# Zero matmuls beside attention's first steps, constants and four weight chunks moved into the first dense tile

## The chip, the cores and the metric

One Trainium2 chip, one core of it. The metric is the device time of one execution in microseconds (us); lower is better. An engine is named as the profile names it: PE (TensorE, matmuls), ACT (ScalarE), DVE (VectorE), POOL (GpSimd), SP (SyncE, which here only issues DMAs).

## What is computed

Attention over 4 x 8 heads of 576 positions, with two kinds of sparse mask, then a dense feed-forward layer, then a routed mixture of 8 experts in which a row may also skip the experts.

```python
def reference(q, k, v, w_in, w_out, w_skip, w_gate, w1, w2):   # cut to what matters
    s = q @ k^T / sqrt(64), kept where: heads 0..3: 0 <= i - j < 32
                                        heads 4..7: i >= j and i % 32 == j % 32
    x = concat_heads(softmax(s) @ v)                  # (2304, 512)
    h = x @ w_in                                      # 512 -> 2048
    x = (h * sigmoid(1.702 h)) @ w_out                # 2048 -> 512
    do = x @ w_skip > 0;  e = argmax(x @ w_gate);  g = softmax(x @ w_gate)[e]
    return where(do, x + g * (relu(x @ w1[e]) @ w2[e]), x)
```

## The kernel before

The program has three parts that follow each other on PE. **Attention alone**: the first six units of work (a unit is a pair of heads of one batch with two or three blocks of rows) run with nothing beside them. **Dense tiles beside attention**: the feed-forward layer takes nine tiles of 256 tokens; while the first few run, the remaining attention units run between their matmuls. **Routed tiles**: the experts, after the last dense tile.

Attention is written in steps, two for each unit (one for each head of the pair), and `STEPS_ALONE` = 15 of them stand ahead of the first dense tile, which is called tile 0. In a step, PE does `scores` (L1386, every second step: both heads of a unit), `context` (L1408, every second step, of an earlier unit) and `transpose_probs` (L1395, of the head two steps back). Between these, one head goes through four engines: DVE adds the mask and takes the negative maximum (L1034), ACT takes the exponential (L840), DVE inverts the row sum (L1044, L1046), POOL multiplies (`norm`, L693), PE transposes, ACT copies the transposed probabilities (L851), PE does the context and DVE copies it (`copy_ctx`, L1062). Every engine works through its own list in the order written; semaphores tie the lists together. There is no planner.

Weights come as chunks of 128 x 512 floats. SP loads one into one of four buffers, ACT rounds it (`w_hi`, L830) and DVE takes the remainder (`w_lo`, L1018); this frees the buffer. `CHUNKS` is the order and `chunks_at(step)` says which chunks ACT and DVE take in a step. Before, ten chunks are taken in steps 0 to 9, and the other 22 in tile 0: two in each of its first eight steps, one in the next six.

Dense tile `t` has 16 steps. In step `s` PE does `up(s)` (L1436, 12 matmuls of 256 columns into `ph`), the attention step, and `down(s-1)` (L1449, 6 matmuls of 512 columns into `px2`). Between the two, ACT takes a tanh (L907), DVE gates (L1174), ACT and DVE split the result into `g_hi` and `g_lo` (L910, L1183). In tile 0, `up` begins with the head pairs whose context came first and waits for `x_lo` twice: for the first two pairs and then for the other two, whose last context is computed in the last step of attention alone (ACT `x_hi` L866, DVE `x_lo` L1079).

POOL makes every constant of the program (masks, identity, index tables: L613 to L707) ahead of its first `norm`. DVE waits for `masks_made` ahead of its first mask. While attention is alone, the PSUM banks of the dense layer are free, so scores and transposes go to two banks in turn, and contexts too (`ctx_bank`: `pctx` and `px2[1]`).

Of the kernel before, what the change touches and what calls it, by code (L numbers as in the profile page):

```python
# [17 lines left out]
BF16 = mybir.dt.bfloat16  # L18
# [82 lines left out]
UALONE = 3 * (PAIRS // 2)  # L101
ALONE = 2 * UALONE

# [15 lines left out]
CHUNKS = [ch for group in UP_GROUPS[:-2] for ch in group]  # L119
LATE_UP = [ch for group in UP_GROUPS[-2:] for ch in group]  # L120
EARLY = len(CHUNKS) + 2
for f in range(FB):
    CHUNKS += [UPCH + f] + (LATE_UP[f - 2:f - 1] if f >= 2 else [])


def chunks_at(step):

    if step < EARLY:
        return range(step, step + 1)
    s = step - STEPS_ALONE  # L130
    if s < 0:
        return range(0)
    start = EARLY + s + min(s, len(LATE_UP))
    return range(min(start, NCH), min(start + (2 if s < len(LATE_UP) else 1), NCH))


assert sorted(CHUNKS) == list(range(NCH)) and EARLY < STEPS_ALONE
# [41 lines left out]
def program(nc, qT, kT, vw, wf, wg, we, out):  # L179
    ctx = ExitStack()  # L180
    with ctx:
# [58 lines left out]
        ffn = ExitStack()  # L240
        mask_first = sb("mask_first", [LQ, LWIN], to=ffn)
# [85 lines left out]
        masks_made = sem("masks_made")  # L327
        gate_w_in = sem("gate_w_in")
# [162 lines left out]
        def ctx_bank(m):  # L491
            return px2[1] if m < UALONE and m % 2 else pctx


        @block.sync
        def _(sp):
# [44 lines left out]
            load_chunk(0)  # L541
            load_v(0)
            load_qk(1)
            for n in range(1, RAW - 1):
                load_chunk(n)
            load_v(1)
            for step in range(STEPS_ALONE + BT * FB):
                for n in chunks_at(step + RAW - 1):
                    load_chunk(n)
                for i in range(len(PAIR_ORDER)):  # L550
# [53 lines left out]
        def _(pool):  # L604
            made = [0]

            def link(ins):
# [4 lines left out]
            NEG = -1e9 * D ** 0.5  # L612
            link(nc.gpsimd.memset(mask_first[:, :], 0.0))  # L613
# [8 lines left out]
            link(nc.gpsimd.affine_select(out=mask_local[:, :], in_=mask_local[:, :], compare_op=ALU.is_ge, fill=NEG,  # L622
                                         base=STRIDE - 1 - (LWIN - LQ), pattern=[[1, LWIN]], channel_multiplier=-1))

            n = CLS * max(SCLS)
            link(nc.gpsimd.memset(mask_class[:, :], 0.0))
            link(nc.gpsimd.affine_select(out=mask_class[:, :], in_=mask_class[:, :], compare_op=ALU.is_ge, fill=NEG,
                                         base=0, pattern=[[-1, n]], channel_multiplier=1))
            by_class = mask_class[:, :].rearrange("p (r j) -> p r j", j=CLS)
            link(nc.gpsimd.affine_select(out=by_class, in_=by_class, compare_op=ALU.is_ge, fill=NEG,  # L630
                                         base=CLS - 1, pattern=[[CLS, max(SCLS)], [0, CLS]], channel_multiplier=-1))
            nc.gpsimd.memset(ident[:, :], 0.0).then_inc(masks_made, 1)
            pool.wait_ge(masks_made, 1)
            link(nc.gpsimd.affine_select(out=ident[:, :], in_=ident[:, :], compare_op=ALU.not_equal, fill=1.0,
                                         base=0, pattern=[[-1, P]], channel_multiplier=1))
            link(nc.gpsimd.memset(upto[:, :, :], 1.0))
            link(nc.gpsimd.affine_select(out=upto[:, :, :], in_=upto[:, :, :], compare_op=ALU.is_ge, fill=0.0,
                                         base=0, pattern=[[1, E], [-1, E]], channel_multiplier=0))
            link(nc.gpsimd.iota(tile_no[:, :, :], pattern=[[1, T1], [0, E]], base=0, channel_multiplier=0,
                                allow_small_or_imprecise_dtypes=True))  # L640
            link(nc.gpsimd.memset(ones[:, :], 1.0))
            link(nc.gpsimd.affine_select(out=below[:, :], in_=ones[:, :], compare_op=ALU.is_gt, fill=0.0,
                                         base=0, pattern=[[1, P]], channel_multiplier=-1))
            link(nc.gpsimd.iota(expert_base[:, :], pattern=[[N, E]], base=0, channel_multiplier=0,
                                allow_small_or_imprecise_dtypes=True))
            link(nc.gpsimd.iota(slot_base[:, :], pattern=[[N, E]], base=0, channel_multiplier=0,
                                allow_small_or_imprecise_dtypes=True))
            link(nc.gpsimd.iota(first_wins[:, :], pattern=[[-1, E]], base=E, channel_multiplier=0,
                                allow_small_or_imprecise_dtypes=True))
            link(nc.gpsimd.iota(token_f[:, :], pattern=[[P, TJ]], base=0, channel_multiplier=1,  # L650
                                allow_small_or_imprecise_dtypes=True))
            link(nc.gpsimd.memset(gate_w[:, :, E + 1:GW], 0.0))

            link(nc.gpsimd.iota(slot_no[:, :], pattern=[[1, 2 * P]], base=0, channel_multiplier=0,
                                allow_small_or_imprecise_dtypes=True))

            link(nc.gpsimd.iota(token_parts[:, :, 0], pattern=[[0, TJ]], base=0, channel_multiplier=1,
                                allow_small_or_imprecise_dtypes=True))
            link(nc.gpsimd.iota(token_parts[:, :, 1], pattern=[[P, TJ]], base=(NT - 1) * TT, channel_multiplier=0,
                                allow_small_or_imprecise_dtypes=True))  # L660
            link(nc.gpsimd.memset(token_parts[:, :, 2], -float(NOROW)))

            link(nc.gpsimd.memset(same_column[:, :], 0.0))
            for k in range(KD):
                link(nc.gpsimd.affine_select(out=same_column[:, :], in_=same_column[:, :], compare_op=ALU.not_equal, fill=1.0,
                                             base=-GW * k, pattern=[[-1, E + 1]], channel_multiplier=1))

            link(nc.gpsimd.memset(add_halves[:, :], 0.0))
            for a in range(2):
                link(nc.gpsimd.affine_select(out=add_halves[:, :], in_=add_halves[:, :], compare_op=ALU.not_equal, fill=1.0,  # L670
                                             base=-REST * a, pattern=[[-1, REST]], channel_multiplier=1))
            link(nc.gpsimd.memset(tick[:, 0:3], 0.0))


            def take_waits(before):
# [1082 lines left out]
```

## Time and profile before

| | us |
|---|---|
| median of 3 runs | 693.3 (693.17 to 694.23) |
| span of the profiled execution | 691.4 |
| lies around the span, to the median | 1.9 |
| first matmul of the program | 4.69 |
| first transpose of probabilities | 14.25 |
| first matmul of dense tile 0 | 40.73 |
| first matmul of dense tile 1 | 104.16 |

The profiled execution has no other time of its own than its span; its 1.9 us to the median are the launch and the end around the first and the last instruction. Times of rows are counted from the start of the span. A matmul's duration holds its way through the array, so for a row of matmuls the distance from one start to the next tells what each costs.

### The profile page before, as it was taken

The page shows a single profiled execution, that of the slowest core. Times are in us where ns is not written, and L with a number is a line of the kernel's source. Part 1 is how long each engine was busy: PE and PEld are TensorE (multiplying, and loading weights), DVE is VectorE, ACT ScalarE, POOL GpSimd, SP SyncE. Part 2 cuts the span into 40 slices and gives each one's busy share as a digit, 9 for nine tenths or more (in the row PEclk, how much of TensorE's full clock was granted, in tenths as well). Part 3 has the DMA queues.
Part 4 walks back from the last instruction along what each step waited for, and adds up shares of the span by engine and source line. Part 5 has one row for each costly group of instructions (what it writes and reads, how often), then busy time and mean ns, then how long its engine had stood idle before and what let it go on. Part 6 is the DMA issues. An engine that isn't in the chain of part 4 may idle for free.

```text
span 691.4 us, 13029 instructions
## 1 busy us (share of the span) xinstructions
PE 655.4 (95%) x4497; PEld 562.8 (81%) x4498; DVE 381.4 (55%) x1358; ACT 355.8 (51%) x1025; POOL 145.4 (21%) x175
## 2 busy tenths in 40 slices
PE   2889999999999999999999999999999999999983
PEld 2568888888888889988989899898887778887862
DVE  3867774555456534334344243343657797677951
ACT  4787765555655533333323333334445775656740
POOL 6344421232223102001001010010022442223411
PEclk9999999999999999999999999999999999999997
DMA  7447724333421250200201102002235787586910
GB/s 260 149 151 242 248 78 162 110 86 106 166 77 42 79 171 1 92 1 1 92 1 34 58 0 91 0 0 77 77 107 169 216 306 237 197 262 196 300 63 14
DMA packets 45154, 81.54 MB, mean 118 GB/s; under 512 B 6594, under 2 KB 10690, under 8 KB 45088
## 3 DMA queue, kind: packets, MB, share of 16 engines
q1 hardware_dynamic: 41360, 75.01, 32.9%
q0 software_dynamic: 3184, 4.64, 2.2%
q10 hardware_dynamic: 544, 1.05, 0.4%
q8 instruction: 37, 0.61, 0.4%
q14 instruction: 29, 0.24, 0.1%
HBM read 65.06 MB, written 17.47 MB: 119 GB/s over the span
## 4 chain that ended last, share of the span: by engine, by line
PE 85%; POOL 4%; DVE 3%; issue 2%; ACT 2%; DMA 2%; POOLq 0%; DVEq 0%
PE ph L1436 28%; PE px L1449 28%; PE py L1574 6%; PE pe_h L1537 5%; PE pscore L1386 3%; PE pctx L1408 3%; PE ptrans L1395 3%; PE pe_h L1541 2%; PE py L1578 2%; PE ph L1460 1%; POOL probs L693 1%; PE phT L1557 1%; POOL slot_table L701 1%; DMA slot_table<-slot_row,slot_i 1%; ACT probs L840 1%
## 5 line engine op out<-in xcount | busy, mean ns | idle before, releaser
L1436 PE MATMUL ph<-x_hi,w_hi 128*128 128x256 f32 x576 | 165.9, 288 | 1.3 <-DVE x_lo L1079 1.3
L1174 DVE SCALAR_TENSOR_TENSOR gated<-gated,ph 128x256 f32<-128x256 f32 x144 | 60.6, 421 | 187.7 <-ACT gated L907 187.0
L1436 PE MATMUL ph<-x_lo,w_hi 128*128 128x256 f32 x576 | 160.4, 279 | 0.0
L1436 PE MATMUL ph<-x_hi,w_lo 128*128 128x256 f32 x576 | 160.3, 278 | 0.0
L1449 PE MATMUL px<-w_hi,g_hi 128*128 128x512 f32 x288 | 117.7, 409 | 0.0
L1436 PEld LDWEIGHTS ph<-x_hi,w_hi 128*128 128x128 f32 x576 | 108.3, 188 | 8.4 <-issue 3.3
L1449 PE MATMUL px<-w_hi,g_lo 128*128 128x512 f32 x288 | 113.6, 394 | 0.0
L1449 PE MATMUL px<-w_lo,g_hi 128*128 128x512 f32 x288 | 113.0, 392 | 0.0
L1436 PEld LDWEIGHTS ph<-x_lo,w_hi 128*128 128x128 f32 x576 | 108.7, 189 | 3.6
L1436 PEld LDWEIGHTS ph<-x_hi,w_lo 128*128 128x128 f32 x576 | 108.6, 189 | 0.0
L907 ACT ACTIVATE gated<-ph 128x256 f32<-128x256 f32 x144 | 55.0, 382 | 102.0 <-PE ph L1436 100.0
L910 ACT ACTIVATE g_hi<-gated 128x256 fp32r<-128x256 f32 x144 | 60.2, 418 | 73.0 <-DVE gated L1174 72.5
L693 POOL TENSOR_TENSOR probs<-probs,row_inv 96x384 f32<-96x384 f32 (+2 forms) x64 | 63.4, 991 | 153.6 <-DVE row_inv L1046 153.6
L1183 DVE SCALAR_TENSOR_TENSOR g_lo<-gated,g_hi 128x256 fp32r<-128x256 f32 x144 | 60.2, 418 | 44.7 <-ACT g_hi L910 44.7
L701 POOL DMA_INDIRECT slot_table<-slot_row,slot_i x18 | 21.1, 1172 | 253.7 <-DVE slot_base L1167 250.7
L1018 DVE TENSOR_TENSOR w_lo<-w_raw,w_hi 128x512 fp32r<-128x512 f32 x96 | 66.8, 720 | 3.8 <-ACT w_hi L830 2.2
L840 ACT ACTIVATE probs<-probs,neg_max 96x128 f32<-96x128 f32 (+2 forms) x176 | 67.4, 386 | 0.0
L1449 PEld LDWEIGHTS px<-w_hi,g_lo 128*128 128x128 f32 x288 | 54.1, 188 | 11.6
L830 ACT ACTIVATE w_hi<-w_raw 128x512 fp32r<-128x512 f32 x96 | 57.5, 624 | 6.8 <-DMA w_raw<-wf 6.1
L1449 PEld LDWEIGHTS px<-w_hi,g_hi 128*128 128x128 f32 x288 | 54.1, 188 | 6.8 <-DVE g_lo L1183 0.3
L1449 PEld LDWEIGHTS px<-w_lo,g_hi 128*128 128x128 f32 x288 | 54.3, 189 | 6.5
L1018 DVE TENSOR_TENSOR w_lo<-more_raw,w_hi 128x512 fp32r<-128x512 f32 x64 | 41.8, 685 | 1.4 <-ACT w_hi L830 1.1
(218 smaller groups left out, 1023.9 us busy)
## 6 DMA issues: line engine op xcount, KB each, us to landing
w_raw<-we SPq DMA_DIRECT2D x64, 256.0 KB
more_raw<-we SPq DMA_DIRECT2D x64, 256.0 KB
w_raw<-wf SPq DMA_DIRECT2D x32, 256.0 KB
vs<-vw SPq DMA_DIRECT2D x16, 384.0 KB, 3.5
qs<-qT SPq DMA_DIRECT2D x16, 288.0 KB, 3.9
ks<-kT SPq DMA_DIRECT2D x16, 288.0 KB, 4.4
xT_dram<-x_stage SPq DMA_DIRECT2D x16, 288.0 KB, 3.1
x_lo<-xT_dram SPq DMA_DIRECT2D x8, 512.0 KB, 3.8
```

The lines of the kernel that those rows point to most:

```text
L693: nc.gpsimd.tensor_tensor(probs[i][0:nq, 0:nu, 0:nk], probs[i][0:nq, 0:nu, 0:nk], row_inv[i][0:nq, 0:nu].unsqueeze(2).broadcast_to([nq, nu ...
L830: nc.scalar.activation(w_hi[:, at], raw(slot), ACT.Copy).then_inc(w_hi_done, 1)
L840: last = nc.scalar.activation(probs[i][0:nq, u, 0:nk], probs[i][0:nq, u, 0:nk], ACT.Exp, bias=neg_max[i][0:nq, u:u + 1], scale=-1.0, accum ...
L907: nc.scalar.activation(gated[s % 2][:, :], ph[s % 2][:, 0:TT], ACT.Tanh, scale=1.702 / 2).then_inc(tanh_done, 1)
L910: nc.scalar.activation(g_hi[s % 2][:, :], gated[s % 2][:, :], ACT.Copy, scale=0.5).then_inc(g_hi_done, 1)
L1018: nc.vector.tensor_tensor(w_lo[:, at], raw(slot), w_hi[:, at].bitcast(F32), ALU.subtract).then_inc(w_lo_done, 1)
L1174: nc.vector.scalar_tensor_tensor(gated[s % 2][:, :], gated[s % 2][:, :], 1.0, ph[s % 2][:, 0:TT], ALU.add, ALU.mult).then_inc(gated_done, 1)
L1183: nc.vector.scalar_tensor_tensor(g_lo[s % 2][:, :], gated[s % 2][:, :], 0.5, g_hi[s % 2][:, :].bitcast(F32), ALU.mult, ALU.subtract).then_ ...
L1436: last = nc.tensor.matmul(ph[f % 2][:, 0:TT], up_w(w, k, f), x[p][:, k, :], start=(at == 0 and n == 0), stop=(at == KD - 1 and n == 2))
L1449: last = nc.tensor.matmul(px2[j][:, :], g[f % 2][:, j * P:(j + 1) * P], down_w(w, f), start=(f == 0 and n == 0), stop=(f == FB - 1 and n = ...
L1537: last = nc.tensor.matmul(pe_h[o][:, :], x[p][:, k, :], e_up_w(w, p, k, o), start=(k == 0 and n == 0), stop=(k == KD - 1 and n == 2))
L1574: last = nc.tensor.matmul(py[h][:, :], g[:, f, :], e_down_w(w, p, f), start=(f == 0 and n == 0), stop=(f == EFB - 1 and n == 2))
```

## The change

POOL first fills a tile `zero_x` with zeros and then makes only the masks and the identity ahead of its first `norm`; the class mask, which the first units use, comes first, and DVE waits for the other two masks only at the first local unit (`LOCAL_STEP`). The other constants are made in tile 0, in nine groups, each after the `norm` of that step. PE multiplies zeros by zeros into the bank `px2[1]`: 20 matmuls of 512 columns ahead of its first scores and 4 after every step of attention alone, 80 in all. Since that bank is taken, contexts alone go to the one bank `pctx`, so a context waits for the copy of the one before. Of the weight chunks, six instead of ten are taken in attention alone, in steps 4 to 9; 26 come in tile 0, two in each of its steps 0 to 12. A chunk is loaded two steps ahead instead of three. The chunk for `down(f)` is now taken in step `f`, which is one step ahead of its use.

```diff
+LOCAL_STEP = 2 * min(m for m, (_, c, _) in enumerate(UNITS) if c in LOCAL)
...
-CHUNKS = [ch for group in UP_GROUPS[:-2] for ch in group]
-LATE_UP = [ch for group in UP_GROUPS[-2:] for ch in group]
-EARLY = len(CHUNKS) + 2
+LATE_UP = [ch for group in UP_GROUPS[1:] for ch in group]
+UP_AHEAD = 2
+EARLY = GF + UP_AHEAD
+FIRST_CHUNK, AHEAD = 4, 2
+WARM_FIRST, WARM_STEP = 20, 4
+CHUNKS = [*UP_GROUPS[0], *LATE_UP[:UP_AHEAD]]
 for f in range(FB):
-    CHUNKS += [UPCH + f] + (LATE_UP[f - 2:f - 1] if f >= 2 else [])
+    CHUNKS += [UPCH + f, *LATE_UP[UP_AHEAD + f:UP_AHEAD + f + 1]]
...
-    if step < EARLY:
-        return range(step, step + 1)
...
+    if step < STEPS_ALONE:
+        n = step - FIRST_CHUNK
+        return range(n, n + 1) if 0 <= n < EARLY else range(0)
+    start = EARLY + 2 * (step - STEPS_ALONE)
+    return range(min(start, NCH), min(start + 2, NCH))
...
         def ctx_bank(m):
-            return px2[1] if m < UALONE and m % 2 else pctx
+            return pctx
...
+            nc.gpsimd.memset(zero_x[:, :], 0.0).then_inc(zeros_made, 1)
+            link(nc.gpsimd.memset(mask_class[:, :], 0.0))
...
+            def constants(s):
+
+                if s == 0:
+                    link(nc.gpsimd.memset(upto[:, :, :], 1.0))
...
             for step in range(STEPS_ALONE + BT * FB):
                 if 1 <= step <= NSEQ:
                     norm(step - 1)
                 t, s = divmod(step - STEPS_ALONE, FB)
+                if t == 0:
+                    constants(s)
...
             for step in range(STEPS_ALONE):
+                if step == LOCAL_STEP:
+                    dve.wait_ge(masks_made, 2)
                 scores_part(step)
...
-                wait(pe, ctx_copied, m - 1 if m <= UALONE else m)
+                wait(pe, ctx_copied, m)
...
+            def zeros(n):
+
+                for _ in range(n):
+                    nc.tensor.matmul(px2[1][:, :], zero_x[:, 0:P], zero_x[:, :], start=True, stop=True)
+
+            pe.wait_ge(zeros_made, 1)
+            zeros(WARM_FIRST)
             for step in range(STEPS_ALONE):
                 attention(step)
+                zeros(WARM_STEP)
```

On PE, at the start of the program, these rows stood before (scores of units 0 and 1, then transposes and the next scores and context):

```order
L1386 MATMUL pscore<-ks,qs 108x108 x6
L1386 MATMUL ph<-ks,qs 126x126 x4
L1395 MATMUL ptrans<-ident,probs 108x108 x3
L1395 MATMUL px_0<-ident,probs 108x108 x3
L1386 MATMUL pscore<-ks,qs 108x108 x6
L1408 MATMUL pctx<-probsT,vs 64x108 x6
```

And these stand there now (L1659 is the line of `zeros`, L1401, L1410 and L1423 are scores, transposes and contexts):

```order
L1659 MATMUL px_1<-zero_x 128x512 x20
L1401 MATMUL pscore<-ks,qs 108x108 x6
L1659 MATMUL px_1<-zero_x 128x512 x8
L1401 MATMUL ph<-ks,qs 126x126 x4
L1410 MATMUL ptrans<-ident,probs 108x108 x3
L1659 MATMUL px_1<-zero_x 128x512 x4
L1410 MATMUL px_0<-ident,probs 108x108 x3
L1659 MATMUL px_1<-zero_x 128x512 x4
L1401 MATMUL pscore<-ks,qs 108x108 x6
L1423 MATMUL pctx<-probsT,vs 64x108 x6
```

PE works in order, so the scores of unit 0 now stand behind 20 zero matmuls, and from one unit's scores to the next there are eight more than before.

On POOL, the start of the program was the following before (up to the first index tables):

```order
L626 MEMSET mask_class 126x126
L627 AFFINE_SELECT mask_class<-mask_class 126x126
L630 AFFINE_SELECT mask_class<-mask_class 126x126
L632 MEMSET ident 128x128
L634 AFFINE_SELECT ident<-ident 128x128
L636 MEMSET upto 1x64
L637 AFFINE_SELECT upto<-upto 1x64
L639 IOTA tile_no 1x112
L641 MEMSET ones 128x128
L642 AFFINE_SELECT below<-ones 128x128
L644 IOTA expert_base 128x8
```

Now the end of the masks is followed by the norms of attention alone (L706), and the first constants stand between norms of tile 0:

```order
L637 AFFINE_SELECT mask_local<-mask_local 96x128
L706 TENSOR_TENSOR probs<-probs,row_inv 108x3x108 x2
L706 TENSOR_TENSOR probs<-probs,row_inv 126x2x126 x2
L706 TENSOR_TENSOR probs<-probs,row_inv 108x3x108 x2
L706 TENSOR_TENSOR probs<-probs,row_inv 126x2x126 x2
L706 TENSOR_TENSOR probs<-probs,row_inv 96x384 x7
L655 MEMSET upto 1x64
L656 AFFINE_SELECT upto<-upto 1x64
L658 IOTA tile_no 1x112
L706 TENSOR_TENSOR probs<-probs,row_inv 96x384
```

The first norm no longer stands behind the constants; the last of the 15 norms ahead of them is that of step 15, tile 0's first.

## Rows read from the trace of the kernel before

**Rows 1.** The page: granted clock in 40 slices, in tenths of full speed.

```profile
PEclk9999999999999999999999999999999999999997
```

**Rows 2.** Windows: start:end, length, busy of PE, PEld, DVE, ACT, POOL.

```profile
14.00:37.50 23.50, 20.44 (x137) 14.46 (x137) 17.73 (x93) 17.74 (x71) 7.75 (x12) 1.00 0.56 183
...
54.90:104.20 49.30, 49.30 (x417) 43.18 (x417) 36.61 (x162) 37.11 (x131) 18.79 (x14) 1.00 0.57 183
```

**Rows 3.** Timeline of PE: start, duration, engine, line, operation [idle before <-releaser].

```profile
4.69 1.42 PE L1386 MATMUL pscore<-ks,qs 64*108 64x108 f32 x12 [4.69 <-DMA ks<-kT]
...
14.25 0.79 PE L1395 MATMUL ptrans<-ident,probs 108*108 108x108 f32 x3 [7.26 <-POOL probs L693]
...
15.65 1.42 PE L1386 MATMUL pscore<-ks,qs 64*108 64x108 f32 x12
...
24.08 0.78 PE L1395 MATMUL px<-ident,probs 108*108 108x108 f32 x3 [0.68 <-POOL probs L693]
...
28.18 0.68 PE L1395 MATMUL px<-ident,probs 126*126 126x126 f32 x2
...
33.58 0.74 PE L1395 MATMUL px<-ident,probs 96*128 96x96 f32 x3 [0.86 <-POOL probs L693]
34.26 1.60 PE L1386 MATMUL pscore<-ks,qs 64*96 64x128 f32 x12
...
38.63 0.90 PE L1386 MATMUL pscore<-ks,qs 64*96 64x128 f32 x12
39.51 0.72 PE L1408 MATMUL px<-probsT,vs 128*64 128x96 f32 x12
...
40.73 0.36 PE L1436 MATMUL ph<-x_hi,w_hi 128*128 128x256 f32 x1
...
42.94 0.38 PE L1436 MATMUL ph<-x_hi,w_hi 128*128 128x256 f32 x1 [1.26 <-DVE x_lo L1079]
...
48.61 0.39 PE L1449 MATMUL px<-w_lo,g_hi 128*128 128x512 f32 x1
48.84 0.40 PE L1449 MATMUL px<-w_hi,g_lo 128*128 128x512 f32 x1
...
51.96 0.48 PE L1449 MATMUL px<-w_hi,g_hi 128*128 128x512 f32 x1
```

**Rows 4.** Timeline of POOL, from its first mask to its first norm.

```profile
0.97 0.20 POOL L613 MEMSET mask_first<- 96x128 f32 x1 [0.29 <-POOLq L1751]
...
5.20 0.14 POOL L636 MEMSET upto<- 1x64 f32 x1
...
8.83 0.11 POOL L663 MEMSET same_column<- 128x9 f32 x1
...
10.37 0.15 POOL L668 MEMSET add_halves<- 128x64 f32 x1
...
13.46 0.74 POOL L693 TENSOR_TENSOR probs<-probs,row_inv 108x324 f32<-108x324 f32 x1
```

**Rows 5.** Timeline of DVE: the inverse of the first head's row sums.

```profile
8.57 0.17 DVE L1046 RECIPROCAL row_inv<-row_sum 108x3 f32<-108x3 f32 x1
```

**Rows 6.** Chain of waits in tile 0: start, time on the chain, engine, line.

```profile
54.98 0.83 PE pscore L1386 x12
55.81 0.65 PE pctx L1408 x12
56.45 0.40 PE ptrans L1395 x3
```

**Rows 7.** Timeline: the last remainder of x, then two of tile 0's steps.

```profile
42.13 0.76 DVE L1079 TENSOR_TENSOR x_lo<-x_stage,x_hi 128x256 fp32r<-128x256 f32 x2 [0.79 <-ACT x_hi L866]
...
49.69 1.28 DVE L1018 TENSOR_TENSOR w_lo<-w_raw,w_hi 128x512 fp32r<-128x512 f32 x2
```

**Rows 8.** Timeline of POOL: norms alone and in tile 0.

```profile
39.60 0.82 POOL L693 TENSOR_TENSOR probs<-probs,row_inv 96x384 f32<-96x384 f32 x1 [1.42 <-DVE row_inv L1046]
...
53.23 2.12 POOL L693 TENSOR_TENSOR probs<-probs,row_inv 96x384 f32<-96x384 f32 x1 [1.57 <-DVE row_inv L1046]
```

More of the change, by code:

```diff
@@ L118 @@
 UP_GROUPS = [[k * (FB // GF) + g for k in range(KD)] for g in range(FB // GF)]
-CHUNKS = [ch for group in UP_GROUPS[:-2] for ch in group]
-LATE_UP = [ch for group in UP_GROUPS[-2:] for ch in group]
-EARLY = len(CHUNKS) + 2
+LATE_UP = [ch for group in UP_GROUPS[1:] for ch in group]
[4 more added lines that the diff above has]
+CHUNKS = [*UP_GROUPS[0], *LATE_UP[:UP_AHEAD]]
 for f in range(FB):
-    CHUNKS += [UPCH + f] + (LATE_UP[f - 2:f - 1] if f >= 2 else [])
+    CHUNKS += [UPCH + f, *LATE_UP[UP_AHEAD + f:UP_AHEAD + f + 1]]
 def chunks_at(step):
-    if step < EARLY:
-        return range(step, step + 1)
[L130 to L137, printed above, removed]
+    if step < STEPS_ALONE:
[3 more added lines that the diff above has]
+    return range(min(start, NCH), min(start + 2, NCH))
+assert sorted(CHUNKS) == list(range(NCH)) and FIRST_CHUNK + EARLY <= STEPS_ALONE
 def unit(m):
@@ L240, in program @@
         ffn = ExitStack()
+        zero_x = sb("zero_x", [P, CH], BF16, to=ffn)
         mask_first = sb("mask_first", [LQ, LWIN], to=ffn)
@@ L327, in program @@
         masks_made = sem("masks_made")
+        zeros_made = sem("zeros_made")
         gate_w_in = sem("gate_w_in")
@@ L540, in _ @@
             load_qk(0)
-            load_chunk(0)
             load_v(0)
             load_qk(1)
-            for n in range(1, RAW - 1):
-                load_chunk(n)
             load_v(1)
+            loaded = 0
             for step in range(STEPS_ALONE + BT * FB):
-                for n in chunks_at(step + RAW - 1):
+                for n in range(loaded, max([loaded, *(n + 1 for n in chunks_at(step + AHEAD))])):
                     load_chunk(n)
+                    loaded = n + 1
                 for i in range(len(PAIR_ORDER)):
@@ L612, in _ @@
             NEG = -1e9 * D ** 0.5
+            n = CLS * max(SCLS)
+            nc.gpsimd.memset(zero_x[:, :], 0.0).then_inc(zeros_made, 1)
+            link(nc.gpsimd.memset(mask_class[:, :], 0.0))
+            link(nc.gpsimd.affine_select(out=mask_class[:, :], in_=mask_class[:, :], compare_op=ALU.is_ge, fill=NEG,
+                                         base=0, pattern=[[-1, n]], channel_multiplier=1))
+            by_class = mask_class[:, :].rearrange("p (r j) -> p r j", j=CLS)
+            nc.gpsimd.affine_select(out=by_class, in_=by_class, compare_op=ALU.is_ge, fill=NEG, base=CLS - 1,
+                                    pattern=[[CLS, max(SCLS)], [0, CLS]], channel_multiplier=-1).then_inc(masks_made, 1)
+            pool.wait_ge(masks_made, 1)
+            link(nc.gpsimd.memset(ident[:, :], 0.0))
+            link(nc.gpsimd.affine_select(out=ident[:, :], in_=ident[:, :], compare_op=ALU.not_equal, fill=1.0,
+                                         base=0, pattern=[[-1, P]], channel_multiplier=1))
             link(nc.gpsimd.memset(mask_first[:, :], 0.0))
@@ L621, in _ @@
                                          base=LWIN - LQ, pattern=[[-1, LWIN]], channel_multiplier=1))
[L622 to L647, printed above, removed]
@@ L657, in _ @@
[L657 to L672, printed above, removed]
+            nc.gpsimd.affine_select(out=mask_local[:, :], in_=mask_local[:, :], compare_op=ALU.is_ge, fill=NEG, base=STRIDE - 1 - (LWIN - LQ),
+                                    pattern=[[1, LWIN]], channel_multiplier=-1).then_inc(masks_made, 1)
@@ L675, in take_waits @@
+            pool.wait_ge(masks_made, 2)
             def take_waits(before):
@@ L703, in scatter_slots @@
                                             oob_is_err=False).then_inc(slots_stored, 16)
-            link(nc.gpsimd.memset(fill_rows[:, :, :], NOROW))
-            pool.dma_start(slot_table.rearrange("(p j) c -> p j c", p=P), fill_rows[:, :, :]).then_inc(table_filled, 16)
             for step in range(STEPS_ALONE + BT * FB):
```

53 lines of the change are left out of this document (44 added, 9 removed).

## Prediction, before the changed kernel was run

> **What bounds the kernel now.** I read the windows first, to see which engine fills which stretch. From 54.90 to 104.20 us PE is busy all of the time, 49.30 of 49.30, and from then on nearly so; in 14.00 to 37.50 it is busy 20.44 of 23.50 [rows 2]. So PE's work after the start of tile 0 sets the end, and whatever lets that work begin earlier shortens the whole run by as much, if nothing behind it gives way. The change touches only what lies ahead of 104 us.
>
> Then the timeline of PE. The reader is to see three things. First, PE scores unit 0 at 4.69 and then waits 7.26 us, for POOL's first norm [rows 3]. The inverse that this norm needs is there at 8.57 + 0.17 = 8.74, but POOL makes constants until 13.46 [rows 4, 5]: 4.7 us of the start are POOL's alone. Second, PE is slow: the same scores of a local unit take 1.60 us at 34.26 and 0.90 at 38.63 [rows 3], the two levels of TensorE's clock, 1.2 and 2.4 GHz. The page's clock row prints full speed in these slices all the same [rows 1]; it has no record this early, so I read the level from the durations. The rise lies near 37.5, at the end of a stretch in which PE had worked without a pause since 33.58, 3.9 us; the pause ahead of it was 0.86. An earlier unbroken stretch, from 24.08 to 28.18 + 0.68 = 28.86, had not raised it. Third, at tile 0's start PE does half of `up(0)`, at 40.73, and waits for the second half until 42.94, 1.26 us of it for `x_lo` [rows 3].
>
> **The change, part by part.** I follow four marks: the first transpose T0 (before 14.25), the scores of unit 2 (15.65), those of unit 7 (38.63, the last in attention alone), and the second half of `up(0)` (42.94) [rows 3].
>
> *The first zeros.* No row shows a fill of this size; a mask of half the bytes takes 0.20 [rows 4], so 0.2 to 0.4, say 0.35: PE starts at 0.97 + 0.35 + 0.05 = 1.37. No row has a bf16 matmul of 512 columns either. The nearest is the dense layer's with 512 columns, 48.84 - 48.61 = 0.23 apart at full clock [rows 3]; at half clock the ratio of the scores, 1.6 / 0.9, up to 2, makes 0.41 to 0.46, say 0.43. From below, a narrower type could halve 0.23 to 0.12. From above, if they cost what the 96-column transposes cost per column (0.40 for three [rows 6], 0.13 each), it would be 0.71. I take 0.23, for it has the same shape. Twenty at half clock are 8.6 us without a pause, over twice the 3.9 that ended in the rise. I put the rise 5.1 us in, at 6.5; the bounds are 3.9 us (5.3) and the end of the twenty (10.0). Then 12 run at 0.43 and 8 at 0.23: they end at 1.37 + 5.16 + 1.84 = 8.4 (7.8 to 10.0). So scores that could start at 4.69 start 3.7 us later.
>
> *Constants out of the way.* Scores took 1.42 at half clock, so 0.8 now: done at 9.2. From the end of the first scores (4.69 + 1.42 = 6.11) to the inverse took 2.63, since mask, exponential and inverse follow at once; the norm is 0.74 [rows 3 to 5]. With 0.1 for two handoffs T0 comes at 9.2 + 2.63 + 0.74 + 0.1 = 12.65, against 14.25: **1.6 us earlier**. Of the 4.7 that POOL held, the zeros take most back.
>
> *To unit 2.* Two transposes at 0.43 and eight zeros at 0.23 follow: 12.65 + 0.86 + 1.86 = 15.4 against 15.65, **0.25 earlier**; before, there were no zeros here.
>
> *Five units, from unit 2 to unit 7.* Before: 38.63 - 15.65 = 22.98, 4.6 each. At full clock a local unit costs PE 0.83 for scores, 0.65 for the context and twice 0.40 for transposes, 2.28 [rows 6]; a strided one some 0.15 less. Eight zeros add 1.86: 4.0 to 4.14. Now PE is the fullest engine, and I add 0.2 for waits: 4.24, five are 21.2 (20.0 without waits, 23.0 if the pace stays). Unit 7 is then scored at 36.6, **2.0 earlier**. Without chunks in four of the steps ACT and DVE have less to do. The wait for one context bank is free: the copy that it waits for is two steps, some 4 us, old.
>
> *To tile 0.* Scores, context, one transpose and four zeros, 0.83 + 0.65 + 0.40 + 0.93 = 2.8, put `up(0)` at 39.4; before it came 2.1 after the scores. It is 1.3 earlier. But its second half is no longer as late: the last context ended at 39.51 + 0.72 = 40.23 and the last `x_lo` at 42.13 + 0.76 = 42.89, 2.66 later [rows 3, 7]; a copy, a rounding and the remainder of 0.76 make up that time, with DVE's other work between them, so 2.1 to 2.66 may be had. The last context now ends at 36.6 + 1.48 = 38.1, `x_lo` at 40.2 to 40.75, and the first half of `up(0)` is done at 40.1. The second half starts at 40.6, **2.3 earlier**.
>
> *Tile 0.* The four chunks cost ACT and DVE four more conversions, in steps 8 to 12, which had one chunk and now have two. Steps with two chunks are in the trace: most of the first eight lie in the window in which PE never waits [rows 2], so PE's up and down hide them. The chunk for `down(f)` is now ready one step ahead: the pair of step 1 starts at 49.69, its first half is done at 50.33, and `down(1)` starts at 51.96 [rows 3, 7]: 1.6 us to spare. If that is gone, each late step costs what it is late. SP issues a chunk when the buffer of four chunks ago is free, two steps or 7 us ahead. The constants, 13.46 - 5.20 = 8.26 us, go to nine steps: the longest group is 10.37 - 8.83 = 1.54 [rows 4], and POOL is idle 1.57 between norms of tile 0 [rows 8]. They cost nothing while they fit there.
>
> *Sum.* Tile 0 keeps its small waits, so the end comes 2.3 earlier: span 689.1, and with the 1.9 around it **691.0**, against the median of 693.3. For the earliest rise and no waits in the units it is 2.3 + 0.6 + 1.2 = 4.1 earlier; for a rise at the end of the twenty, 1.6 less, 0.7 earlier.
>
> **Two rules weighed.** The waits of T0 and the 0.8 of transposes in each unit show no sign by themselves of what counts for the clock [rows 3, 6]. The Trainium skill, TensorE: Matmul & The Clock Gate, Part 4, says that transposes do not count as work towards the full clock the way matmuls do. By it the first stretch alone might not hold the clock up; this becomes the slower rival below. The same page, Part 1, gives 426.7 and 215.7 ns for bf16 matmuls of 512 columns at the two levels; by it 60 zeros would cost some 1 us less than 0.23 each, and the sum would be near 690.
>
> A norm of 0.82 alone takes 2.12 in tile 0, while DVE's `w_lo` pair runs [rows 7, 8]. The Trainium skill, SBUF — State Buffer, Who interferes with whom, says that a DVE operation with two SBUF inputs shuts out a GpSimd operation that reads SBUF, not one that only writes. By it the memsets and iotas fit anywhere, and only the affine selects of four groups could be held; the rows show the first half of it.
>
> **The rivals.**
> *The pace stays* (13%). If the chain of a head through DVE, ACT and POOL sets 4.6 per unit, and not PE, then unit 7 is scored at 15.4 + 22.98 = 38.4, `x_lo` is ready 1.5 + 2.66 later, at 42.5, and 0.4 is left: 692.9. For it speaks that ACT was busy 17.74 of 23.50 [rows 2]; against it, that PE was busier, at half clock.
> *The zeros are nearly free* (9%). At 0.12 each, or in gaps that were there anyway, with an early rise: 3.6 earlier, 689.7. Against it: PE runs in order and is the fullest engine.
> *The clock does not hold* (6%), the other side. If zeros don't raise it, or it falls between scores and transposes, a unit costs PE 2.28 x 1.8 + 8 x 0.43 = 7.5 instead of 4.6. With all five, +14.5, and with T0, the way to unit 2 and to tile 0 near +20: 713. It decides early: one unit at half clock costs 3.3 more than I counted, and the whole gain is gone. Against it: PE hardly pauses any more, and the clock, once up at 37.5, held through the pause of 1.26 ahead of 42.94 [rows 3].
> *Tile 0 gives it back* (9%). If constants of over 1.57 push norms, or the down chunk is late by more than its 1.6: a norm ends at 53.23 + 2.12 = 55.35 and its transpose comes at 56.45 [rows 6, 8], 1.1 to spare; a select held for a pair of 1.28 in two groups costs little, a late chunk in many steps 0.3 to 0.5 each. Some 2 us, 693.0; up to 695 if it is every step.
>
> **How the numbers follow.** The forecast has 63%, at 691.0, with its own range of 689.6 to 692.3. What this kernel's runs can tell from no change is about 0.2%, 1.4 us. Faster by more: most of the forecast and the free zeros, 0.69. Within: the pace that stays, half of the tile that gives back, and the tail of a late rise, 0.18. Slower: the clock and the rest, 0.13. The range leaves out the clock's rival and the ends of the others: 689.2 to 693.4.
>
> **What would show it.** Right: zeros from about 1.4 that become shorter near 6.5, T0 near 12.6 with a norm just ahead of it, scores of unit 7 near 36.6 that take 0.90, the second half of `up(0)` near 40.6, tile 1 near 102. Wrong: scores of 1.4 to 1.6 after 10 us; PE waiting on POOL or ACT in each unit; `down` waiting for `w_lo`, or transposes for norms, in tile 0; zeros over 0.3 apart at full clock.

## The result, and the profile after

| | before | forecast | after |
|---|---|---|---|
| median of 5 runs, us | 693.3 | 691.0 (689.2 to 693.4) | 688.84 (686.59 to 689.71) |

The ratio is 0.9931, with a 95% interval of 0.9914 to 0.9947: 4.5 us between the medians where 2.3 were forecast. The direction was right, and the time lies 0.4 us below the range. The changed kernel, run again in five more rounds (`f3_changed_again`), had 688.63 and a ratio of 0.9942 [0.9929, 0.9955].

The profiled execution of the changed kernel took 686.6, the fastest of its five; that of the repetition took 688.4, 0.2 below its median of 688.63. So I read both.

| us from the span's start | before | forecast | after | after, repeated |
|---|---|---|---|---|
| first transpose T0 | 14.25 | 12.65 | 11.59 | 12.46 |
| scores of unit 2 | 15.65 | 15.4 | 14.01 | 14.89 |
| scores of unit 7 | 38.63 | 36.6 | 35.26 | 36.04 |
| `up(0)`, first half | 40.73 | 39.4 | 37.72 | 38.50 |
| `up(0)`, second half | 42.94 | 40.6 | 39.19 | 39.97 |
| tile 1 | 104.16 | 101.9 | 100.65 | 101.46 |
| first routed tile | 517.18 | | 513.65 | 514.38 |
| end of the span | 691.4 | 689.1 | 685.0 | 686.6 |

The timeline of PE in the profiled execution of the changed kernel, at the marks of [rows 3] and at the last expert's tile (L1659 zeros, L1401 scores, L1410 transposes, L1423 contexts, L1451 `up`, L1552 the expert's first matmul):

```profile
1.55 5.89 PE L1659 MATMUL px<-zero_x 128*128 128x512 bf16 x20 [1.55 <-POOL zero_x L617]
7.37 0.82 PE L1401 MATMUL pscore<-ks,qs 64*108 64x108 f32 x12
...
11.59 0.49 PE L1410 MATMUL ptrans<-ident,probs 108*108 108x108 f32 x3 [0.93 <-POOL probs L706]
11.91 1.03 PE L1659 MATMUL px<-zero_x 128*128 128x512 bf16 x4
12.77 0.44 PE L1410 MATMUL px<-ident,probs 108*108 108x108 f32 x3
...
14.01 0.82 PE L1401 MATMUL pscore<-ks,qs 64*108 64x108 f32 x12
...
35.26 0.90 PE L1401 MATMUL pscore<-ks,qs 64*96 64x128 f32 x12
...
37.72 0.47 PE L1451 MATMUL ph<-x_hi,w_hi 128*128 128x256 f32 x1
...
39.19 0.39 PE L1451 MATMUL ph<-x_hi,w_hi 128*128 128x256 f32 x1 [0.41 <-DVE x_lo L1092]
...
658.49 0.39 PE L1593 MATMUL py<-w_lo,h_rest 128*128 128x512 f32 x1
659.30 0.47 PE L1552 MATMUL pe_h<-w_hi,xe_hi 128*128 128x512 f32 x1 [0.42 <-issue]
```

Four zeros take 12.77 - 11.91 = 0.86, so 0.215 each at full clock. Twenty take 7.37 - 1.55 = 5.82, which is 7 x 0.43 + 13 x 0.215: the clock rose some 3 us after the first zero. From there to tile 0 every score is short (0.90 at 35.26, where before they took 1.60 up to 34.26 [rows 3]), and the wait for `x_lo` is 0.41 instead of 1.26.

POOL, in its timeline, makes masks only, then waits for the first inverse, and makes constants between norms of tile 0:

```profile
0.97 0.53 POOL L617 MEMSET zero_x<- 128x512 bf16 x1 [0.29 <-POOLq L1774]
...
5.30 0.29 POOL L637 TENSOR_SCALAR_AFFINE_SELECT mask_local<-mask_local 96x128 f32<-96x128 f32 x1
10.80 0.73 POOL L706 TENSOR_TENSOR probs<-probs,row_inv 108x324 f32<-108x324 f32 x1 [5.22 <-DVE row_inv L1059]
...
42.13 2.12 POOL L706 TENSOR_TENSOR probs<-probs,row_inv 96x384 f32<-96x384 f32 x1 [4.01 <-DVE row_inv L1059]
44.20 0.14 POOL L655 MEMSET upto<- 1x64 f32 x1
44.41 0.28 POOL L656 TENSOR_SCALAR_AFFINE_SELECT upto<-upto 1x64 f32<-1x64 f32 x1
44.77 0.32 POOL L658 IOTA tile_no<- 1x112 f32 x1
45.87 2.05 POOL L706 TENSOR_TENSOR probs<-probs,row_inv 96x384 f32<-96x384 f32 x1 [0.79 <-DVE row_inv L1059]
```

After the three constants POOL still waits 0.79 for the next head. Then the windows, which the prediction did not open behind tile 1. First the kernel before, its tile 0 and its routed stage:

```profile
42.90:104.10 61.20, 59.95 (x502) 52.45 (x503) 45.46 (x202) 46.82 (x164) 24.70 (x16) 1.00 0.54 174
517.20:691.30 174.10, 157.36 (x822) 128.27 (x821) 121.11 (x244) 100.79 (x199) 50.72 (x47) 0.97 0.59 195
```

and the same two after:

```profile
39.20:100.60 61.40, 60.17 (x502) 52.45 (x503) 47.59 (x206) 48.76 (x168) 30.09 (x43) 1.00 0.60 192
...
513.70:685.00 171.30, 157.35 (x822) 128.26 (x821) 120.69 (x244) 100.79 (x199) 51.46 (x47) 0.98 0.61 198
```

Tile 0 costs 0.2 more. But the routed stage, of which the change touches no instruction, is 2.8 shorter with the same PE work, 157.36 and 157.35. PE waits less there; its waits in that stage before,

```profile
PE phT L1585 <- DVE h_lo L1223: 1.7, 3, 0.8
PE pe_h L1537 <- DVE w_lo L1018: 1.6, 1, 1.6
PE pxT L1514 <- DMA xg<-x_dram,gather_slots: 1.4, 1, 1.4
```

and after:

```profile
PE phT L1600 <- DVE h_lo L1238: 1.3, 3, 0.5
PE pe_h L1552 <- issue: 0.4, 1, 0.4
```

The wait for gathered rows is gone, and that ahead of the last expert is 0.4 instead of 1.6. So of the 6.4 us by which this span is shorter, 3.5 are won ahead of tile 1 and 2.8 in the routed stage; in the repetition, of 4.8, 2.7 and 2.0. The middle, from tile 1 to the first routed tile, is 413.0, 413.0 and 412.9.

### The profile page after: what moved, and what is told of

It reads as the page before. It is cut to its first block, busy times and chain, and to the rows that moved or that the text cites. A ratio compares the mean times of both kernels' runs of the same rounds, so it can differ in the third digit from the quotient of the medians.

```text
span 685.0 us, 13197 instructions
## 1 busy us (share of the span) xinstructions
PE 664.5 (97%) x4577; PEld 563.4 (82%) x4578; DVE 379.1 (55%) x1358; ACT 355.7 (52%) x1025; POOL 147.0 (21%) x176
## 4 chain that ended last, share of the span: by engine, by line
PE 90%; DVE 3%; POOL 2%; issue 2%; ACT 2%; DVEq 0%; POOLq 0%
PE ph L1451 28%; PE px L1464 28%; PE py L1589 7%; PE pe_h L1552 6%; PE pscore L1401 3%; PE py L1593 3%; PE pe_h L1556 3%; PE ptrans L1410 3%; PE pctx L1423 2%; PE px L1659 1%; PE phT L1572 1%; POOL probs L706 1%; PE ph L1475 1%; PE pxT L1529 1%; PE ph L1481 1%
## 5 line engine op out<-in xcount | busy, mean ns | idle before, releaser
L1451 PE MATMUL ph<-x_hi,w_hi 128*128 128x256 f32 x576 | 166.0, 288 | 0.4 <-DVE x_lo L1092 0.4
L1451 PE MATMUL ph<-x_lo,w_hi 128*128 128x256 f32 x576 | 160.4, 279 | 0.0
L1451 PE MATMUL ph<-x_hi,w_lo 128*128 128x256 f32 x576 | 160.3, 278 | 0.0
L1451 PEld LDWEIGHTS ph<-x_hi,w_hi 128*128 128x128 f32 x576 | 108.2, 188 | 7.6 <-issue 3.3
L1451 PEld LDWEIGHTS ph<-x_lo,w_hi 128*128 128x128 f32 x576 | 108.7, 189 | 3.6
L1451 PEld LDWEIGHTS ph<-x_hi,w_lo 128*128 128x128 f32 x576 | 108.6, 188 | 0.0
L706 POOL TENSOR_TENSOR probs<-probs,row_inv 96x384 f32<-96x384 f32 (+2 forms) x64 | 64.7, 1010 | 149.7 <-DVE row_inv L1059 149.7
L1031 DVE TENSOR_TENSOR w_lo<-w_raw,w_hi 128x512 fp32r<-128x512 f32 x96 | 64.3, 699 | 0.8
```

The lines of the kernel that those rows point to most:

```text
L706: nc.gpsimd.tensor_tensor(probs[i][0:nq, 0:nu, 0:nk], probs[i][0:nq, 0:nu, 0:nk], row_inv[i][0:nq, 0:nu].unsqueeze(2).broadcast_to([nq, nu ...
L1031: nc.vector.tensor_tensor(w_lo[:, at], raw(slot), w_hi[:, at].bitcast(F32), ALU.subtract).then_inc(w_lo_done, 1)
L1451: last = nc.tensor.matmul(ph[f % 2][:, 0:TT], up_w(w, k, f), x[p][:, k, :], start=(at == 0 and n == 0), stop=(at == KD - 1 and n == 2))
```

## Experiments

Two questions: which part of the change wins ahead of tile 1, and why does a stage that was not changed get shorter? Every ratio is to the kernel before, run on the same chip; the marks are those of each kernel's own profiled execution.

### Parts of the change

**No zeros** (`e1_no_zeros`).

```diff
-WARM_FIRST, WARM_STEP = 20, 4
+WARM_FIRST, WARM_STEP = 0, 0
```

> The changed kernel without any zero matmul. Main theory (the end moves one to one with the second half of the first up, and TensorE's level in attention alone is set by the zeros): the first transpose comes near 9.6, a unit costs 4.6 at half clock as before, scores of unit 7 near 34.5 to 35.5, the second half of the first up near 39.5 to 40.3, so 0.5 to 1.5 us slower than the changed kernel and some 3 us faster than before. Rival (the zeros are the gain): over 3 us slower than the changed kernel, near the kernel before. Rival (part of the gain lies in the routed stage, from the moved chunks and constants): the routed stage stays some 3 us shorter than in the trace of before.

Measured: 688.99, ratio 0.9942 [0.9923, 0.9962], the same as with the zeros. Its timeline of PE:

```profile
4.77 1.42 PE L1401 MATMUL pscore<-ks,qs 64*108 64x108 f32 x12 [4.77 <-DMA ks<-kT]
...
9.57 0.79 PE L1410 MATMUL ptrans<-ident,probs 108*108 108x108 f32 x3 [2.51 <-POOL probs L706]
...
11.39 1.42 PE L1401 MATMUL pscore<-ks,qs 64*108 64x108 f32 x12
...
34.85 0.90 PE L1401 MATMUL pscore<-ks,qs 64*96 64x128 f32 x12
...
38.89 0.38 PE L1451 MATMUL ph<-x_hi,w_hi 128*128 128x256 f32 x1 [1.36 <-DVE x_lo L1092]
```

T0 comes at 9.57, 2.0 ahead of the changed kernel and 4.7 ahead of before. The five units then take 34.85 - 11.39 = 23.5 at mostly half clock, against 21.25 with zeros; so the zeros win back 2.2 in five units, most of what they had lost ahead of unit 2 (14.01 - 11.39 = 2.6), and no more. Tile 1 starts at 100.29, with zeros at 100.65 and 101.46: ahead of tile 1 the zeros cost 0.4 to 1.2. That the medians agree all the same comes, by the traces, from the routed stage, which takes 174.3 here, as before, and 171.4 and 172.2 with zeros; why is the second question. The gain ahead of tile 1 is not the zeros'.

**Zeros ahead of the first scores only**, 20 (`e2_burst_only`) and 12 (`e4_short_burst`): `WARM_FIRST, WARM_STEP = 20, 0` and `12, 0`.

> Only the 20 zeros at the start, none after the steps. Main theory (the zeros after the steps cost PE time and the clock holds without them): scores of local units stay at 0.90 all the way, a unit takes 3.8 to 4.0 instead of 4.25, the second half of the first up comes near 37, 2 us earlier than in the changed kernel, and so does the end: 686 to 687. Rival (the clock needs the zeros after each step): scores go back to 1.4 to 1.6 within attention alone, units take 4.6, and the end is 1 to 2 us later than in the changed kernel.

> 12 zeros at the start and none after the steps. Main theory: in the changed kernel the clock rose some 3 us after the first zero; if it rises inside 12 zeros (5.1 us at half clock), the scores of unit 0 start near 5.6, the first transpose near 9.8, the second half of the first up near 35.3, and the time is 3.5 to 4 us below the changed kernel: 685. Rival (12 are too few or the clock falls without zeros): scores at 1.4 to 1.6, and the time is that of the run without zeros plus 1 us.

Measured: 692.21, 0.9976 [0.9959, 0.9992], and 691.03, 0.9953 [0.9937, 0.9969]. The windows of the first, up to and behind T0 (the seventh number is the granted clock):

```profile
5.60:12.40 6.80, 3.86 (x33) 2.18 (x32) 2.38 (x25) 2.32 (x12) 0.73 (x2) 1.00 0.90 313
12.60:26.00 13.40, 11.51 (x80) 8.26 (x79) 9.38 (x54) 10.14 (x39) 4.55 (x7) 0.50 0.44 135
```

Having scored two units, PE pauses for the first norm:

```profile
12.19 0.57 PE L1410 MATMUL ptrans<-ident,probs 108*108 108x108 f32 x3 [2.94 <-POOL probs L706]
```

and the clock falls to half right behind that pause of 2.94 us; with 12 zeros it is up from 7.2 and falls at 10.7, within a pause of the same length. The eight zeros between the scores of units 0 and 1 shorten it to 0.93 in the changed kernel, and there the clock stays up. Tile 1 starts at 104.97 and 104.35, no earlier than before. My expectation that a burst alone would hold the clock was wrong.

**Constants ahead of the norms again**, with all zeros (`e3_constants_first`).

```diff
+            for s in range(9):
+                constants(s)
...
-                if t == 0:
-                    constants(s)
```

> The changed kernel with all constants made ahead of the first norm again, as before; zeros, chunks and the context bank as changed. Main theory: POOL is done near 13.8, the first transpose comes near 14.6 instead of 11.6, and the whole time is later by that less what the pauses then hold, 2.5 to 3 us slower than the changed kernel. Rival (the constants in tile 0 cost something there): the loss is 1.5 us or less.

Measured: 692.25, 0.9975 [0.9962, 0.9987]: 3.4 slower than the change. The first norm comes at 13.59, T0 at 14.38 behind a pause of 2.23, and the clock, up from 7.4, falls:

```profile
7.50:14.20 6.70, 4.65 (x35) 2.33 (x33) 2.90 (x28) 2.32 (x12) 4.76 (x23) 1.00 0.37 123
14.30:17.70 3.40, 3.10 (x11) 1.92 (x13) 0.34 (x2) 1.45 (x6) 1.31 (x3) 0.50 0.84 302
```

Tile 1 starts at 104.94, before at 104.16: with POOL's start as it was, the zeros win nothing there. What this kernel still gains over the kernel before lies in the routed stage, 172.6 against 174.2.

**The constants alone** (`f6_constants_only`): no zeros, and chunks, their loads and the context banks as before.

```diff
-WARM_FIRST, WARM_STEP = 20, 4
-CHUNKS = [*UP_GROUPS[0], *LATE_UP[:UP_AHEAD]]
+WARM_FIRST, WARM_STEP = 0, 0
+CHUNKS = [ch for group in UP_GROUPS[:-2] for ch in group]
...
-            return pctx
+            return px2[1] if m < UALONE and m % 2 else pctx
```

> The kernel before with only POOL's start changed: masks with the class mask first, the other constants in tile 0; chunks, SP's order and both context banks as before, no zeros. Theory one (the constants are the whole gain): first transpose near 9.6, tile 1 near 100.3, 689. Theory two (the early chunks are the next thing in the way: ACT takes a chunk in each of the first steps, and in the trace of before it waited for the second one until 10.13, ahead of the second head's exponential): the second head's transpose comes near 13 instead of 10.7, 1 to 2 us of the gain are left, 691.5 to 692.5.

Measured: 690.66, 0.9968 [0.9956, 0.9981], between the two theories; tile 1 at 101.86. The constants' move alone brings T0 to 9.41, as in `e1`, but not the second head:

```profile
9.41 0.79 PE L1411 MATMUL ptrans<-ident,probs 108*108 108x108 f32 x3 [2.51 <-POOL probs L707]
12.01 0.78 PE L1411 MATMUL px<-ident,probs 108*108 108x108 f32 x3 [1.81 <-POOL probs L707]
```

ACT, in its own timeline, is held by a chunk that the changed kernel no longer takes there:

```profile
8.99 0.63 ACT L844 ACTIVATE w_hi<-w_raw 128x512 fp32r<-128x512 f32 x1 [0.86 <-DMA w_raw<-wf]
9.53 0.37 ACT L854 ACTIVATE probs<-probs,neg_max 108x108 f32<-108x108 f32 x1
```

The exponentials of the second head stand behind it; its transpose comes at 12.01, in `e1` at 10.67. So the constants held the first norm, and behind them the chunks hold the second: at tile 1 the constants' move alone is worth 2.3 of the 3.9 of `e1`. How much of the other 1.6 is the chunks' is not shown: the context banks and the order of loads differ too, the clock was at full speed at other times (from 24.95 to 31.78 and from 38.61 here, from 32.88 in `e1`), and the chunks' move without the constants' was run with zeros only (`e3`).

### The routed stage

**Both kernels again** (`f1_before_again`, `f3_changed_again`), with no edit.

> The kernel before once more, as a control: how far do two executions of one program differ, and where? Main theory (the change acts ahead of dense tile 1 only, and what differs behind it is scatter): ratio 1.000 within 0.002; tile 1 starts within 1 us of 104.16; the routed stage, 174.2 in the first trace, comes out anywhere between 171 and 175. Rival (the routed stage of before is always near 174.2 and the changed kernel's always near 171.4): 174 again.

> The changed kernel once more, for its scatter. Main theory: ratio 0.993 to 0.995 to before; the zeros' clock rises 3 to 6.5 us after the first of them, so the first transpose lies between 11.5 and 13.2 and tile 1 between 100.6 and 102.2; the routed stage scatters from 171 to 175 as in the control. Rival: routed stage near 171.4 again.

Measured: 693.5, 0.9998 [0.9981, 1.0014], and 688.63, 0.9942 [0.9929, 0.9955]. From the first routed tile to the end they take 175.1 and 172.2. The difference stays, though each is one execution, and that of `f1`, 694.5, lies 1.0 above its median. In it PE waited 2.0 ahead of a transposition in the second routed tile, and the clock was at half from 553.43 to 556.85.

**Fewer zeros at the start** (`f4_burst12_step4`): `WARM_FIRST, WARM_STEP = 12, 4`.

> 12 zeros at the start instead of 20, still 4 after each step. Main theory (the first burst stands in the path of unit 0's scores, and the clock holds while pauses stay under some 2 us): the burst ends 1.7 us sooner if the clock rises inside it, the first transpose comes near 10 and the end 1.7 us earlier than in the changed kernel, 687.2; if the rise comes later, 1 us or less. Rival (20 are needed for the rise): scores of unit 0 and of later units at 1.4 to 1.6, 2 us or more slower than the changed kernel.

Measured: 693.48, 1.0005 [0.9994, 1.0015]. Eight zeros less, and the whole gain is gone, though the second half of `up(0)` and tile 1 come at 39.24 and 100.70, as after. It is lost ahead of the last expert:

```profile
659.52 0.39 PE L1593 MATMUL py<-w_lo,h_rest 128*128 128x512 f32 x1
663.79 0.58 PE L1552 MATMUL pe_h<-w_hi,xe_hi 128*128 128x512 f32 x1 [3.88 <-DVE w_lo L1031]
```

The releaser named does not explain it: by DVE's records the eighth `w_lo` of this expert, the one that PE waits for here, was done at 651.33, and its `xe_lo` at 656.99. In the window 661.5 to 662.6 the DMA queues carry one thing:

```profile
DMA packets 1, 0.02 MB, mean 15 GB/s; under 512 B 0, under 2 KB 0, under 8 KB 0
## 3 DMA queue, kind: packets, MB, share of 16 engines
q8 instruction: 1, 0.02, 5.4%
```

This is a load of instructions: 16 KB, in the trace's records at 661.59 and done at 662.55; PE goes on 1.24 later. And within the pause the clock falls (the seventh number again):

```profile
662.00:668.80 6.80, 5.01 (x12) 3.91 (x12) 1.63 (x3) 0.00 (x0) 1.13 (x1) 0.50 0.04 9
```

So 3.4 us of longer pause than after and some 2.5 of work at half clock (5.01 busy that would be half as long) make up 6 of the 6.6 us by which the stage is longer than after. I take q8 for the queue of PE's list: the page of the changed kernel has 36 such loads on it beside PE's 4577 matmuls and 4578 weight loads, some 254 of these to a load. In all thirteen traces the first matmul of the last expert stands 1.24 to 1.56 us behind the end of a 16 KB load on q8. Only the load's own time differs: in the changed kernel it ends at 657.81, while PE still works until 658.88, and PE waits 0.4; in the kernel before a second load follows the first and ends at 664.32, as PE's work ends, and PE waits 1.6. Such a second load right behind the first stands in all five traces with 0 or 12 added matmuls (table below) and in none of the others. The code says why there is a load: all experts but the last are written out in a row, and with eight tiles, as here, the last is that in the `Else` of `If(total > E)`, behind a copy of itself and a loop, over which every engine jumps. The Trainium skill, Runtime: NRT & Kernel Launch, Instruction fetch mechanics, says that instructions come in blocks of 16 KiB, 256 instructions each, and that "Branching breaks sequential prefetch"; the size of the load and its place agree. How the wait goes with the length of PE's list:

| matmuls added to PE's list ahead of tile 0 | kernels | wait ahead of the last expert | first routed tile to the end |
|---|---|---|---|
| 0 | before, `f1`, `e1`, `f6` | 1.6, 1.3, 1.7, 1.6 | 174.2, 175.1, 174.3, 174.3 |
| 12 | `e4` | 1.5 | 173.7 |
| 20 | `e2` | 0.5 | 171.8 |
| 72 | `f4` | 3.9 | 177.9 |
| 80 | after, `f3`, `e3`, `f7`, `f8`, `f9` | 0.4, 0.9, 0.6, 0.5, 0.5, 0.5 | 171.4, 172.2, 172.6, 171.8, 172.2, 171.6 |

The moment at which PE gets there does not sort them: tile 1 starts between 100.2 and 104.9 in the kernels with 80 more, and between 100.3 and 104.8 in those with none.

The wait ahead of the last expert is not all of it: in the mean it falls by 1.0 from the first row of the table to the last, and the stage by 2.5. The rest lies at the second routed tile. There DVE waits for `scatter_slots`, which a DMA brings, ahead of its `rows`, and POOL's next gather waits for those `rows`. In `e1`, and in `f9` below, which differs from it by tiny matmuls alone:

```profile
540.97 0.75 DVE L1338 SCALAR_TENSOR_TENSOR rows<-py,scatter_slots,xg 128x512 f32<-128x512 f32 x1 [2.63 <-DMA scatter_slots<-slot_table]
...
542.24 0.75 DVE L1338 SCALAR_TENSOR_TENSOR rows<-py,scatter_slots,xg 128x512 f32<-128x512 f32 x1 [1.79 <-DMA scatter_slots<-slot_table]
```

DVE's wait is 2.5 to 4.2 in the four traces of the first row, 2.1 in `e4` and 0.8 to 1.8 in the other eight. In the first five PE then waits 1.0 to 2.0 in this tile, for the gathered rows or, in `f1`, for DVE itself; in the others 0.3 at most for those rows. Why this DMA comes later there is open.

If the place of the code is the cause, small matmuls that cost PE next to nothing must bring it about or take it away. The last three kernels test that.

**Twelve zeros, and eight tiny ones for the length** (`f7_burst12_padded`).

```diff
-WARM_FIRST, WARM_STEP = 20, 4
+WARM_FIRST, WARM_STEP = 12, 4
...
+            def tiny(n):
+                for _ in range(n):
+                    nc.tensor.matmul(px2[1][:, 0:GW], zero_x[:, 0:P], zero_x[:, 0:GW], start=True, stop=True)
...
+            tiny(8)
             zeros(WARM_FIRST)
```

> 12 large zeros at the start and 4 after each step, as in the run of 12 and 4, and 8 zeros of 32 columns ahead of them, so that PE's list is as long as in the changed kernel. Theory of code placement (which part of PE's program is loaded when a branch in the routed stage is taken depends on how many instructions stand ahead, and a late load there costs up to 4 us): the wait ahead of the last routed tile's first matmul goes from 3.88 back to 0.4 to 0.9, the routed stage from 177.9 to 171 to 172.5, and the whole to 687 to 688.5. Rival (the routed stage is slow because the dense part ends at another time): the wait stays near 3.9 and the time near 693.

Measured: 686.6, 0.9906 [0.9887, 0.9925], the lowest median of all and just below what I expected. PE at the start and at the last expert:

```profile
1.55 0.39 PE L1659 MATMUL px<-zero_x 128*128 128x32 bf16 x8 [1.55 <-POOL zero_x L617]
1.78 5.18 PE L1664 MATMUL px<-zero_x 128*128 128x512 bf16 x12
6.89 0.82 PE L1401 MATMUL pscore<-ks,qs 64*108 64x108 f32 x12
...
659.12 0.47 PE L1552 MATMUL pe_h<-w_hi,xe_hi 128*128 128x512 f32 x1 [0.49 <-DVE w_lo L1031]
```

Eight matmuls of 0.23 us in all are worth 6.9 against `f4`.

**The kernel before with 80 tiny matmuls** (`f8_before_padded`), 40 ahead of its first scores and 40 while it waits for the first norm; DVE fills the zeros.

```diff
+            tiny(40)
             for step in range(STEPS_ALONE):
...
+                if step == LT:
+                    tiny(40)
```

> The kernel before with 80 matmuls of zeros by 32 columns added where PE waits anyway: 40 ahead of the first scores, 40 ahead of the first transpose (zeros filled by DVE, idle there). The start is held by POOL until 13.46 as before. Theory of code placement: tile 1 starts near 104.2 to 104.8 as before, but the routed stage, 174.2 and 175.1 in two traces of before, comes to 171 to 172.5 as in the changed kernel, so 690.5 to 691.5 without any of the change. Rival (the routed stage is the change's own): routed stage 174 to 175, ratio 1.000.

Measured: 692.48, 0.9984 [0.9974, 0.9994]. The start is as before (tile 1 at 104.60, before at 104.16 and 104.82), the routed stage 172.2, and in it PE waits no more for gathered rows:

```profile
PE phT L1590 <- DVE h_lo L1226: 1.3, 3, 0.5
PE pe_h L1542 <- DVE xe_lo L1219: 0.8, 1, 0.8
PE pe_h L1542 <- DVE w_lo L1020: 0.5, 1, 0.5
```

So a part of the gain, 1.0 us by the medians and some 2 by the traces, is had without any of the change's edits. The time lies above the 690.5 to 691.5 that I expected; the profiled execution, 691.23, lies 1.2 below the median, so the median is the better figure.

**The change with 80 tiny matmuls in place of the zeros** (`f9_no_zeros_padded`), at the same two places.

> The changed kernel with 80 zero matmuls of 32 columns in place of the 80 large ones, at the two places where PE waits: the run without zeros, at the changed kernel's length of PE's list. Theory of code placement: start as in the run without zeros (tile 1 near 100.3 to 101), routed stage 171 to 172.5 instead of 174.3: 685.5 to 687, below the changed kernel. Rival: routed stage 174.3 and 689 as without zeros.

Measured: 687.44, 0.9909 [0.9892, 0.9926], 1.5 less than the same without the tiny ones (`e1`, whose interval it just overlaps). The routed stage takes 171.6, as expected, but the start is not that of `e1`: tile 1 comes at 102.17 instead of 100.29, with the clock at half from 11.56 to 38.87, in an execution of 688.84, 1.4 above the median. The interval is nearly that of `f7`: what zeros are worth at an equal length of the list, these runs do not settle.

## Why the prediction fell short, by its own steps

**The sum** is the step that failed: "Tile 0 keeps its small waits, so the end comes 2.3 earlier". With "The change touches only what lies ahead of 104 us" it took the time behind tile 0 as given, a term of 0. It isn't: 80 more matmuls in PE's list move all of PE's later code, and where the routed stage jumps the wait for instructions went from 1.6 to 0.4 us, and to 0.9 in the repetition. Another 1.4 is the wait for gathered rows in the second routed tile, which is gone; it goes with the length of the list as well, but by what is open. Together the stage is 2.8 and 2.0 shorter in the two traces, where I had 0. In the repetition, whose marks ahead of tile 1 lie 0.2 to 0.9 below the forecast and whose span lies 2.5 below it, this is 2.0 of the 2.5. By medians less of it is secured: the length alone is worth 1.0 in `f8`, with an interval up to 1.8, of the 2.2 by which the forecast missed. No row of before that I had read could give it; the wait itself was there to be seen, 1.6 for a `w_lo` in the routed stage.

**The first zeros** were right but for the moment of the rise. PE starts at 1.55 (said 1.37; the fill takes 0.53, not 0.35), zeros cost 0.43 and 0.215 (said 0.43 and 0.23), and the rise was put at 6.5. In the profiled execution it came at 4.4, below my bound of 5.3, which rested on the one stretch of [rows 3] that had ended in a rise. In the other six executions that begin with these zeros it came at 5.6, 6.2, 6.6, 6.7, 7.2 and 7.4. So 6.5 was a fair middle and my early bound too late: the moment varies by 3 us from run to run. It moves the zeros' end from 8.4 to 7.37, and with it T0, 1.06 earlier than forecast.

**Constants out of the way, to unit 2.** From the scores to T0 4.22, forecast 4.25; from T0 to unit 2 2.42, forecast 2.75, since transposes come 0.32 and four zeros 0.86 after each other.

**Five units:** 21.25, and 21.15 repeated; forecast 21.2. PE's waits from unit 2 to tile 0 are 1.4 in all, for POOL and once for a load of `ks`; I had added 1.0 for five units. The pace did not stay, and zeros were not free.

**To tile 0:** the second half of `up(0)` waits 0.41 for `x_lo`; it starts 39.19 - 36.81 = 2.4 behind the end of the last context, forecast 2.5.

**Tile 0 costs nothing:** 61.4 against 61.2. The constants take 0.1 to 0.35 each between the norms. The `w_lo` pair of [rows 7] runs beside the norm of the step before that of [rows 8]; the norm shown has one of its own beside it, at 53.38, so the reading stands.

**The clock does not hold:** the place was right, between scores and transposes, in kernels that weren't the change; the price, 7.5 for a unit, was not measured, since no run had five units with zeros at half clock. At pauses of 2.23 and 2.94 us ahead of T0 it fell; at 0.93 it held, and with four zeros per step it stayed up to tile 0. By the Trainium skill's rule on transposes (TensorE: Matmul & The Clock Gate, Part 4) it might not have held; no run here parts transposes from pauses, so the rule is neither borne out nor refuted.

**What I took the change to be worth** stands on another footing than I wrote. I had counted 1.6 of the 2.3 to T0, with zeros as the means to a full clock. `e1` shows the full clock to be worth no more ahead of tile 1 than the zeros cost, and `e3` that zeros without the constants' move win nothing at tile 1. That the marks came near the forecast with zeros in place was right arithmetic about their cost, not about their use. The gain at the start is that of the constants, 2.3 of 3.9 at tile 1 (`f6`, `e1`), and of what was moved with them.

## What to carry to other kernels

Before work is added to keep TensorE's clock up, try the same change without it: here it gave back, ahead of tile 1, no more than it took, and the gain there came from 8 us of constants that had stood ahead of the first norm, and in part from the weight chunks that then held the second. When an edit changes the length of an engine's list, look at the stages behind it as well, above all where code jumps; 8 or 80 tiny matmuls more at the start moved this kernel's end by 1 to 7 us, which is as much as a good edit is worth, and a comparison of two kernels should be read with that in mind.

## What the runs showed of the hardware that was not expected

- A load of 16 KB of instructions, 0.9 to 2.0 us long, ended 1.24 to 1.56 us ahead of the first matmul behind a far jump in all thirteen traces. Where it began only after PE had run dry, the pause was 3.88, and from within it the clock was at half for 6.8 us.
- The clock rose 2.9 to 5.9 us after the first of the zeros in seven executions that began with these zeros.
- The one wait that I did not follow to its end: PE's 1.3 to 1.4 for gathered rows in the second routed tile stands in three of the four traces whose list has the old length, and is 0.3 at most in those with 80 more. It goes back to DVE's wait for `scatter_slots`, and what links that DMA to PE's list is open.
